# Splitting the early down tiles later in the expert steps of an attention and two-mixture kernel

## The edit

In the steps after the gate's, the four early down tiles of a step are split at other places of ScalarE's and VectorE's programs. Tile 0 moves from before `keep_u2` of quad 0 to just before `hidden12` of the same quad; tile 1 from before `hidden12` of quad 0 to the end of quad 0; tile 2 from before `keep_u2` of quad 1 to the end of quad 1, ahead of `high_sums`; tile 3 from before `hidden12` of quad 1 to quad 2, ahead of the first piece of the up split. In the gate's step the tiles stay, and the first sums are split in quad 2, ahead of the up split, and no longer at the end of quad 1. No instruction is added or left out.

```diff
 # ScalarE, quad_work(s, i)
                     if i > 0:
                         hidden21(s, i - 1)
+                    if s == GATE and i == 2:
+                        high_sums(s, 0)
+                    if s > GATE and i == 2:
+                        split_down(s * FT + 3)
                     if i == 2:
                         split_up(quad + 1, 0)
                     elif s == 0 and i == 3:
                         split_down(2)
-                    elif 0 < s and i < 2:
+                    elif 0 < s <= GATE and i < 2:
                         split_down(s * FT + 2 * i)
                     keep_u2(s, i)
...
                     hidden11(s, i)
                     if i == 2:
                         split_up(quad + 1, 1)
-                    elif 0 < s and i < 2:
+                    elif 0 < s <= GATE and i < 2:
                         split_down(s * FT + 2 * i + 1)
+                    elif s > GATE and i == 0:
+                        split_down(s * FT)
                     hidden12(s, i)
                     keep_u3(s, i)
+                    if s > GATE and i < 2:
+                        split_down(s * FT + i + 1)
...
-                    elif s >= GATE and i == 1:
+                    elif s > GATE and i == 1:
                         high_sums(s, 0)
```

More of the change, by code:

```diff
@@ L1852, in quad_work @@
                         hidden21(s, i - 1)
+                    if s == GATE and i == 2:
+                        low_sums(s, 0)
+                    if s > GATE and i == 2:
+                        split_down(s * FT + 3)
                     if i == 2:
```

## The program it belongs to

```python
def reference(**kwargs):
    attn_out = _attn_ref(**attn_kwargs)            # 2 x 8 heads, 768 tokens, local and global keys
    x = np.ascontiguousarray(attn_out.transpose(0, 2, 1, 3)).reshape(B * S, H * D)   # 1536 x 512
    x = _moe_ref(x=x, **moe_kwargs)
    return _moe2_ref(x=x, **moe2_kwargs)

def _moe_ref(x, w_in, w_out):
    h = x @ w_in                                   # 512 -> 2048
    g = h * (1.0 / (1.0 + np.exp(-h)))
    return (g @ w_out).astype(np.float32)

def _moe2_ref(x, w_gate, w1, w2):
    logits = x @ w_gate
    logits = logits - logits.max()
    P = np.exp(logits)
    for _ in range(8):
        P /= P.sum(1, keepdims=True) + 1e-09
        P /= P.sum(0, keepdims=True) + 1e-09
        P *= N / E
    out = np.zeros((N, D), dtype=np.float32)
    for e in range(E):                             # 8 experts, 512 -> 1024 -> 512
        h = np.maximum(x @ w1[e], 0.0)
        ye = h @ w2[e]
        out += P[:, e:e + 1] * ye
    return out.astype(np.float32)
```

## Baseline

| | |
|---|---|
| time, median of 3 runs | 1326.7 us (1324.76 to 1327.26) |
| profiled execution, its own time | 1324.31 us |
| its span | 1322.6 us |
| TensorE matmul busy | 1307.4 us (99%), 8119 instructions |
| TensorE weight load busy | 1240.7 us (94%) |
| VectorE busy | 870.5 us (66%) |
| ScalarE busy | 582.5 us (44%) |
| GpSimd busy | 485.9 us (37%) |
| the eight stretches from 344.8 to 850.9 us | 63.20, 63.00, 63.50, 63.30, 63.10, 63.80, 63.10, 63.10 us |

### One profiled run, no edit

One profiled execution on the slowest core, in us unless ns is written; L12 is line 12 of the kernel. 1 busy time (PEld: TensorE's weight loads), 2 busy tenths in 40 slices (PEclk: granted clock), 3 DMA queues, 4 the chain that ended last, 5 costly groups with the idle time before them and its releaser, 6 DMA issues.

```text
span 1322.6 us, 22634 instructions
## 1 busy us (share of the span) xinstructions
PE 1307.4 (99%) x8119; PEld 1240.7 (94%) x8119; DVE 870.5 (66%) x1511; ACT 582.5 (44%) x1161; POOL 485.9 (37%) x498
## 2 busy tenths in 40 slices
PE   8999999999999999999999999999999999999998
PEld 7899999999889898988898988999999999999998
DVE  8777587578697665656575757564655646574666
ACT  7875354344535453636262636242332424233232
POOL 6653021404353535363535342232241514233150
PEclk9999999999999999999999999999999999999999
DMA  9723121314477878786969686879686777868745
GB/s 331 243 89 105 48 72 57 96 49 190 172 305 273 346 278 324 264 339 246 360 230 372 228 338 246 318 263 368 223 293 201 280 265 245 284 236 282 233 150 176
DMA packets 134848, 311.31 MB, mean 235 GB/s; under 512 B 8048, under 2 KB 84176, under 8 KB 126544
## 3 DMA queue, kind: packets, MB, share of 16 engines
q1 hardware_dynamic: 134464, 309.69, 65.2%
q10 hardware_dynamic: 272, 0.13, 0.0%
HBM read 189.16 MB, written 120.64 MB: 234 GB/s over the span
## 4 chain that ended last, share of the span: by engine, by line
PE 83%; DMA 7%; POOL 5%; DVE 2%; issue 1%; ACT 1%; SPq 1%; POOLq 0%; ACTq 0%; DVEq 0%
PE bank L906 40%; PE bank L1015 17%; PE bank L975 11%; PE bank L972 10%; DMA down_raw<-w_down 4%; DMA up_raw<-w_up 3%; PE bank L822 2%; PE bank L805 2%; PE bank L789 1%; POOL dsum L733 1%; POOL dsum L737 1%; DVE up_hl L1728 1%; POOL dsum L735 1%; POOL dsum L732 1%; DMA fast_w<-down_kept 1%
## 5 line engine op out<-in xcount | busy, mean ns | idle before, releaser
L906 PE MATMUL bank<-xc_h,up_hl 128*128 128x384 f32 x2240 | 590.1, 336 | 5.1 <-ACT parts L1293 2.3
L906 PEld LDWEIGHTS bank<-xc_h,up_hl 128*128 128x128 f32 x2240 | 406.5, 188 | 14.8 <-ACT parts L1293 3.7
L906 PE MATMUL bank<-xc_l,up_hl 128*128 128x384 f32 x1120 | 374.7, 335 | 0.0
L975 PE MATMUL bank<-down_hl,hid_h 128*128 128x512 f32 x768 | 237.4, 390 | 0.0
L1015 PE MATMUL bank<-fast_h,fast_w 128*128 128x384 f32 x896 | 234.8, 337 | 0.5 <-DMA fast_w<-down_kept 0.5
L906 PEld LDWEIGHTS bank<-xc_l,up_hl 128*128 128x128 f32 x1120 | 210.3, 188 | 1.4
L975 PEld LDWEIGHTS bank<-down_hl,hid_h 128*128 128x128 f32 x768 | 143.5, 188 | 27.7
L1015 PEld LDWEIGHTS bank<-fast_h,fast_w 128*128 128x128 f32 x896 | 163.1, 187 | 0.8 <-DMA fast_w<-down_kept 0.8
L670 POOL TENSOR_TENSOR up_raw<-up_raw 128x256 f32<-128x256 f32 x48 | 43.2, 901 | 308.4 <-DMA up_raw<-w_up 174.4
L1015 PE MATMUL bank<-fast_l,fast_w 128*128 128x384 f32 x448 | 150.9, 337 | 0.0
L975 PE MATMUL bank<-down_hl,hid_l 128*128 128x512 f32 x384 | 149.9, 390 | 0.0
(11 more groups left out here) (163 smaller groups left out, 1773.7 us busy)
## 6 DMA issues: line engine op xcount, KB each, us to landing
up_kept<-up_hl SPq DMA_DIRECT2D x32, 1792.0 KB, 9.5
up_hl<-up_kept SPq DMA_DIRECT2D x32, 1792.0 KB, 8.8
fast_w<-down_kept SPq DMA_DIRECT2D x56, 1024.0 KB, 5.7
down_kept<-dsum_hl SPq DMA_DIRECT2D x32, 1024.0 KB, 5.1
up_raw<-w_up SPq DMA_DIRECT2D x48, 512.0 KB, 5.2
down_raw<-w_down SPq DMA_DIRECT2D x96, 256.0 KB, 3.1
down_kept<-down_hl SPq DMA_DIRECT2D x32, 512.0 KB, 6.2
v_sb<-vw SPq DMA_DIRECT2D x44, 256.0 KB, 4.7
```

Of the source, the lines that this page charges most:

```text
L906: mm = nc.tensor.matmul(ps[:, 0:HALF], a[quad % UP_BUFS][:, w, k, :], b[x][:, k, :], start=(n == 0 and not add), stop=(n == 5), skip_group ...
L975: mm = nc.tensor.matmul(ps[:], x[a][:, t // 3, t % 3 * P:t % 3 * P + P], w[b], start=start, stop=stop)
```

## Timing with the edit

The edit saved 0.62% of the run time.

The changed kernel takes 1316.07 us, the median of six runs (1315.19 to 1317.13), against 1324.58 us for six runs of the kernel before (1321.92 to 1327.26). The ratio is 0.9938, with a 95% interval of 0.9928 to 0.9947: 8.5 us or 0.6% less. The median before is lower than the 1326.7 us of its first three runs because three more stand beside them now.

A forecast was written before the change was run, and what follows sets the result against it. The prediction took TensorE to bound the kernel and took about 6.5 of 8.5 us of waits for ScalarE's copies off the 1326.7 us base, for 1320.2 us. The range was 1317.5 to 1325.5 us.

The forecast's parts named there:

- The waits for the three copies come from transfers: Behind the gate's step, weight loads wait 3.7 (U2), 3.0 (U3) and 1.8 us (P1), because ScalarE's casts await transfers.
- Landings hardly move, since the loads wait for GpSimd's sums, so the later casts find their data: Quads 0 and 1: tile 1 asked for about 1.3 us later, when landed; tile 2 about 2 us later, landing hardly moved.
- The cast added ahead of the copy of P1 and the one ahead of the U2 copy in quad 2 cost nothing: One 0.62 us cast before each copy: the first costs only if ScalarE is still late, the second has 0.9 us slack.
- About 6.5 of the 8.5 us come off: Over seven steps behind the gate's, most of the weight loads' 8.5 us of waits for ScalarE's copies goes, about 6.5 us.
- The gate's step gains nothing or half a microsecond: In the gate's step, where the first sums are split in quad 2, the gain is nothing or half a microsecond.
- The base: Time of the whole kernel before the change, 1326.7 us from three runs, from which the 1320.2 us forecast was taken.
- The way to a slower kernel, transfers that follow the later splits: Transfers land later, the 8.5 us stay, the cast before P1's copy adds 4.3 us over seven steps: 1331.0 us; slower 0.06.

## Review

### Why the prediction was right in the cause and missed the time

The main cause: in the steps behind the gate's, ScalarE, which runs in program order, stood still at casts of down tiles whose weight loads had not landed, and the copies that TensorE waits for stood behind them: `keep_u2` directly (the U2 copy), and `keep_u3` (the U3 copy) by way of VectorE, whose subtraction for the same tile and whose `add12` waited too. With all four tiles split later and nothing else changed the kernel takes 1316.7 us against 1324.8 us, 8.1 us less, where the whole change on the same chip takes 1316.2 us, 8.7 us less. With the change in place and 14 casts of 0.618 us put back ahead of the U2 copies, but on data long present, it takes 1316.12 us against 1316.07 us, and no weight load waits for the U2 copy: at that place the wait cost time, and no cost of the cast is seen. For the U3 copy the same is argued from the trace: no run put casts back ahead of `hidden12`, and none moved ScalarE's part without VectorE's, so how the gain divides between the two engines is open. The Trainium skill, TensorE: Matmul & The Clock Gate, section Architectural detail: the array is 16× 32×32, not 1× 128×128, calls ScalarE's queue strictly first in, first out; the trace agrees, as the U2 copy started at 731.62 us, 0.53 us behind the cast of tile 2 that had waited 1.63 us.

- *The waits for the three copies come from transfers.* Right. ScalarE's idle time at casts of 1.28 us and 1.63 us in one step is gone after the change, twelve such waits over six steps are gone, and 8.5 us of waits of the weight loads fell to 0.2 us.
- *Landings hardly move, since the loads wait for GpSimd's sums, so the later casts find their data.* Right in what it needed. GpSimd's sums, which start on the landing of tile 1, began 39.96 us behind the previous down phase before and 39.94 us after. The load of tile 2 was issued 0.4 us later. ScalarE asked for tiles 1 and 2 2.0 and 3.0 us later than before, where 1.3 and 2 us had been said; against the old landings the casts came 0.7 and 1.3 us later, and that was enough. The prediction left out that the cast of the sums would come earlier; it came 2.1 us earlier.
- *The cast added ahead of the copy of P1 and the one ahead of the U2 copy in quad 2 cost nothing.* Right: in the changed kernel one wait of 0.2 us for the copy of P1 is left, and none for the U2 copy.
- *About 6.5 of the 8.5 us come off.* This is the step that failed: the term was too small. With the tiles' part alone the kernel took 8.1 us less, and in its trace the seven steps took 7.6 us less; in the trace of the whole change they took 7.1 us less. The 2.0 us held back had no row behind them, and none of the waits for the U2 and U3 copies stayed. With all four tiles moved, steps 7 to 11 take 62.1 to 62.2 us each, which TensorE's work fills. The waits could not be priced one by one: with tiles 0 and 1 alone moved those for the U3 copy (3.0 us) went, those for the U2 copy rose from 3.7 to 7.5 us, and the kernel took 1325.1 us against 1324.0 us. With tiles 2 and 3 alone it took 1319.4 us, and 4.2 us of waits for the U3 copy were left. Moving tiles 0 and 1 was thus worth nothing alone and 3.6 us on top of tiles 2 and 3.
- *The gate's step gains nothing or half a microsecond.* This was too low in the traces, and the times don't settle it. The down phase of the gate's step began at 366.87 and 366.97 us in two traces without the gate's part and at 365.50, 365.75 and 366.09 us in three with it; a wait of 0.8 us for the copy of P1 goes. In the times the whole change beats the tiles' part by 0.5 us (1316.18 and 1316.70 us), with overlapping runs, and the gate's part alone gains 1.0 us with an interval that holds zero. So between the two terms the 2.0 us that the sum lacked can't be divided exactly: 1.6 and 0.5 us by the times, 0.6 and 1.4 us by the traces before and after the change.
- *The base.* The forecast of 1320.2 us was taken from 1326.7 us, the median of three runs of the kernel before; six gave 1324.58 us. That is 2.1 us of the miss of 4.1 us; the other 2.0 us are the difference between the 6.5 us forecast and the 8.5 us measured. The range reached 2.7 us below the forecast, enough for one of the two, not for both.
- *The way to a slower kernel, transfers that follow the later splits.* It came only in small: the load of tile 2 was issued 0.4 us later, less than the 1.3 us by which its cast now follows the old landing. With tiles 0 and 1 alone moved, where tile 2's cast kept its place, its landings were up to 1.1 us later, and there they lengthened the waits.

### What to carry to other kernels

On an engine that runs in program order, an instruction that may wait for a transfer belongs behind the short copies that the bounding engine needs, by as much as the transfer is late; here casts that began 0.7 and 1.3 us behind the old landings, in the step looked at, went with 8.1 us less. When several such waits follow one another, move all of them: moving the first pair alone handed most of its gain over as longer waits at the second (1325.1 us against 1324.0 us), moving the second pair alone gained 4.6 us, and both gained 8.1 us. To tell a wait from the work that stands there, put the same work back on data that is already present.

### What the runs showed of the hardware

In the kernel with only tiles 0 and 1 moved, TensorE's clock was at its lower level for a few microseconds behind one longer wait. Windows of this kernel around its longest wait for the U2 copy (columns as in the windows above):

```profile
598.00:602.00 4.00, 4.00 (x25) 4.00 (x24) 2.01 (x3) 1.21 (x3) 1.98 (x2) 1.00 0.63 173
602.00:604.60 2.60, 0.37 (x3) 0.05 (x1) 0.30 (x1) 0.95 (x3) 0.00 (x0) 1.00 1.06 375
604.60:606.00 1.40, 1.30 (x4) 1.30 (x5) 1.32 (x3) 0.95 (x3) 0.00 (x0) 0.52 0.42 162
606.00:608.00 2.00, 2.00 (x8) 2.00 (x7) 1.41 (x4) 1.23 (x3) 0.00 (x0) 0.50 0.00 0
608.00:610.00 2.00, 2.00 (x13) 2.00 (x13) 1.67 (x3) 1.87 (x4) 0.00 (x0) 0.98 0.00 0
```

After weight loads had stood for 2.65 us, the granted clock was 0.50 to 0.52, the lower level of 1.2 GHz, until about 608 us; matmuls over 384 columns took 522 ns in the median and up to 687 ns instead of 334 ns. The stretch of that step shows 63.78 us of TensorE busy against 62.61 us in the next step, so about 1.2 us more. In the kernel before, the longest such wait was 1.65 us, and the clock stayed at 1.00 behind it; in the kernel with tiles 0 and 1 moved it also stayed at 1.00 behind waits of 1.91 and 1.71 us. So in this trace the time gathered in one wait cost more than its own length. This is one event in one trace, and it may be part of why that kernel was no faster; the runs don't separate it.
